# Another order of the attention prelude: four places for probabilities, and row reciprocals formed for two units at once

## The chip, the cores and the metric

The kernel runs on one core of a Trainium2 chip. The metric is the device time in microseconds (us), the median over several executions. The core has five engines that run their own instruction queues and meet only at semaphores: TensorE (PE in the profile, its weight loads apart as PEld), VectorE (DVE), ScalarE (ACT), GpSimd (POOL) and SyncE (SP), which issues the DMA transfers here.

## What is computed

The reference runs three layers behind each other, in fp32.

```python
scores = scale * np.matmul(q, k.transpose(0, 1, 3, 2))       # (2, 8, 576, 64)
mask = (rel >= 0) & (rel < 64)                               # causal window of 64
scores = np.where(mask, scores, -1e9)
attn = np.exp(scores - np.max(scores, axis=-1, keepdims=True))
attn = attn / (np.sum(attn, axis=-1, keepdims=True) + 1e-09)
x = np.matmul(attn, v)                                       # -> (1152, 512)
h = x @ w_in                                                 # (1152, 2048)
x = (np.maximum(h, 0.0) + np.log1p(np.exp(-np.abs(h)))) @ w_out
for e in range(4):                                           # gated by domain_probs
    out += p[:, e:e + 1] * (np.maximum(x @ w1[e], 0.0) @ w2[e])
```

## The kernel before

**Precision.** Every product of the two MLPs is made of three matmuls on values split in a high and a low part (`xy_hi`, `xy_lo`, `wa_hi`, `wa_lo`, and so on). The high part is a rounded copy, the low part the difference, and both have to be formed by ScalarE, VectorE or GpSimd before TensorE can read them.

**Units.** The attention is cut into 24 units of 192 queries for one pair of heads; two units share one load, called a group. For each unit u, TensorE forms scores (`scores`, L969, three products of 128x128), VectorE adds the mask and takes the row maxima (`masked_scores`, L660), ScalarE takes the exponentials with their row sums (`softmax_exp`, L475), VectorE adds an epsilon and takes the reciprocals (`row_inverse`, L669 and L671), somebody multiplies (`normalise_first` on VectorE, L676, three operations; `normalise` on GpSimd, L417, one), TensorE transposes (`transpose_probs`, L982), ScalarE copies the transpose out of PSUM (`copy_pT`, L484), TensorE weighs the values (`weigh_values`, L995), and ScalarE and VectorE split the result into `xy_hi` (`x_high`, L491) and `xy_lo` (`x_low`, L684).

**Prelude and steps.** The first ten units (`SCORED = 10`) go ahead of the first MLP in a prelude; the first eight give the first 384 tokens, all that the first up product needs. Then the first MLP runs in 48 steps of one tile of 128 hidden columns: an up product (L1008), softplus on ScalarE, VectorE and GpSimd (L499 to L516, L692 to L711, and L424, `lost`), and a down product three steps later (`LAG = 3`, L1028). Each of the first 14 steps carries one more unit of attention along. Behind that the experts follow, in 8 halves, each with seven block products in place of eight (L1059) and with token products (L1072).

**Order.** All is written out by hand: each engine's program is a fixed list, and it waits for counts of semaphores. TensorE's list in the prelude is this, with two further units and four slices of up products behind it (`start_up`):

```python
            scores(0)
            scores(1)
            scores(2)
            transpose_probs(0)
            for j in range(2, UPC - 1):
                scores(j + 1)
                weigh_values(j - 2)
                transpose_probs(j - 1)
            scores(UPC)
            weigh_values(UPC - 3)
            transpose_probs(UPC - 2)
            start_up(0, 0)
```

`UPC` is 8. Read in a row: scores 5, weighing 2, transpose 3, scores 6, weighing 3, transpose 4, and so on. `scores(u)` also waits for the maxima of unit u-2, whose PSUM bank it takes; `transpose_probs(u)` waits for the normalisation of u.

**Weights.** The up weights of the first five tiles are cast by VectorE in the prelude (`up_high`, L834, by the table `FIRST_SPLIT`), and GpSimd forms the low parts in halves (`up_low_half`, L428). The first tile of the down weights is cast by ScalarE (`split_down(0, 0)`, L467) and split by GpSimd (`down_low_half`, L435). Later tiles go by `LATE_SPLIT` and the loops.

## Time and profile before

| | |
|---|---|
| median of 3 runs | 633.1 us (633.09 to 633.54) |
| profiled execution: time, span | 633.1 us, 631.3 us |
| TensorE busy | 622.5 us, 99% of the span |
| VectorE, ScalarE, GpSimd busy | 388.4, 276.3, 87.1 us |
| chain that ended last | PE 95%, DVE 2%, DMA 1%, ACT 1% |
| granted TensorE clock | 1.000 |

The profile is one execution. The busy share of TensorE is over all 631.3 us; the change lies in the first 50, where the attention prelude stands and TensorE has its waits. The chain that ended last is followed back from the last instruction, at each step to what released it.

### The profile page before, as it was taken

How to read it: one execution, taken by the hardware profiler on the slowest of the kernel's cores; microseconds unless marked ns; L12 is line 12 of the kernel's file. 1: busy time of each engine (PE TensorE's matmuls, PEld its weight loads, DVE VectorE, ACT ScalarE, POOL GpSimd, SP SyncE). 2: the span in 40 equal slices, each digit the busy share in tenths (PEclk: the TensorE clock that was granted, in tenths of full speed). 3: DMA queues.
4: the chain of work that ended last, by engine and by line, in shares of the span. 5: the costliest groups of instructions: out<-in, count | busy, mean ns of one | idle time of the engine just before them, and what ended most of it. 6: DMA issues, size and time to landing. Idle time of an engine off the chain costs nothing.

```text
span 631.3 us, 10131 instructions
## 1 busy us (share of the span) xinstructions
PE 622.5 (99%) x3880; PEld 578.8 (92%) x3880; DVE 388.4 (62%) x868; ACT 276.3 (44%) x635; POOL 87.1 (14%) x85
## 2 busy tenths in 40 slices
PE   8989999999999999999999999999999999999997
PEld 7889999999999999998998988988988988988986
DVE  5887665577646588887267277276276376376342
ACT  5887765556545465552342342332332432432410
POOL 2553333323332332000000000000000000000000
PEclk9999999999999999999999999999999999999999
DMA  8905130023200011023103103003003004000012
GB/s 325 385 26 200 69 134 1 33 101 134 67 2 0 2 34 34 1 67 101 35 0 101 34 1 103 31 1 108 27 1 124 11 1 132 3 0 1 2 51 100
DMA packets 11584, 40.78 MB, mean 65 GB/s; under 512 B 2320, under 2 KB 2320, under 8 KB 10256
## 3 DMA queue, kind: packets, MB, share of 16 engines
q1 hardware_dynamic: 11536, 40.13, 18.0%
q8 instruction: 31, 0.51, 0.4%
q14 instruction: 17, 0.14, 0.1%
HBM read 37.77 MB, written 2.36 MB: 64 GB/s over the span
## 4 chain that ended last, share of the span: by engine, by line
PE 95%; DVE 2%; DMA 1%; ACT 1%; issue 0%; SPq 0%
PE banks L1072 31%; PE banks L1059 28%; PE banks L1008 16%; PE banks L1028 16%; PE banks L969 2%; DMA unit_in<-in_units 1%; PE banks L995 1%; PE banks L982 1%; DVE prob L676 1%; DVE prob L660 0%; ACT prob L475 0%; DVE xy_lo L684 0%; DVE wa_hi L834 0%; DVE rinv L671 0%; SPq L322 0%
## 5 line engine op out<-in xcount | busy, mean ns | idle before, releaser
L1072 PE MATMUL banks<-wb_hi,ehid_hi 128*128 128x512 f32 x288 | 112.1, 389 | 0.0
L1072 PE MATMUL banks<-wb_lo,ehid_hi 128*128 128x512 f32 x288 | 112.1, 389 | 0.0
L1072 PE MATMUL banks<-wb_hi,ehid_lo 128*128 128x512 f32 x288 | 112.0, 389 | 0.0
L424 POOL TENSOR_TENSOR sp_c<-sp_e,sp_c 128x384 f32<-128x384 f32 x48 | 64.1, 1336 | 135.4 <-DVE sp_c L692 135.4
L826 DVE SCALAR_TENSOR_TENSOR part<-banks,gate,part 128x512 f32<-128x512 f32 x63 | 47.3, 751 | 55.9 <-PE banks L1072 55.9
L1059 PE MATMUL banks<-T_lo,aop_hi 128*128 128x288 f32 x256 | 75.6, 295 | 0.0
L1059 PE MATMUL banks<-T_hi,aop_lo 128*128 128x288 f32 x256 | 75.6, 295 | 0.0
L1059 PE MATMUL banks<-T_hi,aop_hi 128*128 128x288 f32 x256 | 75.3, 294 | 0.0
L1008 PE MATMUL banks<-xy_hi,wa_hi 128*128 128x384 f32 x192 | 66.3, 345 | 0.0
L1028 PE MATMUL banks<-hid_hi,wb_hi 128*128 128x384 f32 x192 | 65.8, 343 | 0.1
L1072 PEld LDWEIGHTS banks<-wb_hi,ehid_lo 128*128 128x128 f32 x288 | 54.1, 188 | 11.3
L1028 PE MATMUL banks<-hid_hi,wb_lo 128*128 128x384 f32 x192 | 64.3, 335 | 0.0
L1028 PE MATMUL banks<-hid_lo,wb_hi 128*128 128x384 f32 x192 | 64.3, 335 | 0.0
L1008 PE MATMUL banks<-xy_hi,wa_lo 128*128 128x384 f32 x192 | 64.2, 335 | 0.0
L1008 PE MATMUL banks<-xy_lo,wa_hi 128*128 128x384 f32 x192 | 64.2, 334 | 0.0
L1072 PEld LDWEIGHTS banks<-wb_hi,ehid_hi 128*128 128x128 f32 x288 | 54.1, 188 | 11.0
L1072 PEld LDWEIGHTS banks<-wb_lo,ehid_hi 128*128 128x128 f32 x288 | 54.1, 188 | 10.9
L499 ACT ACTIVATE sp_e<-banks 128x384 f32<-128x384 f32 x48 | 23.5, 489 | 76.1 <-PE banks L1008 76.1
L1059 PE MATMUL banks<-B_hi,aop_lo 128*128 128x288 f32 x192 | 56.7, 295 | 0.0
L1059 PE MATMUL banks<-B_lo,aop_hi 128*128 128x288 f32 x192 | 56.6, 295 | 0.0
L1059 PE MATMUL banks<-B_hi,aop_hi 128*128 128x288 f32 x192 | 56.4, 294 | 0.0
L547 ACT ACTIVATE kept<-banks 128x576 f32<-128x576 f32 x16 | 10.4, 650 | 90.9 <-PE banks L1059 90.9
(98 smaller groups left out, 1235.3 us busy)
## 6 DMA issues: line engine op xcount, KB each, us to landing
unit_in<-in_units SPq DMA_DIRECT2D x8, 1024.0 KB, 7.5
raw_a<-in_w SPq DMA_DIRECT2D x16, 512.0 KB, 3.3
raw_b<-in_w SPq DMA_DIRECT2D x16, 512.0 KB, 3.3
raw_a<-in_w_in SPq DMA_DIRECT2D x8, 512.0 KB, 5.5
raw_b<-in_w_out SPq DMA_DIRECT2D x8, 512.0 KB, 4.1
out_dram<-part SPq DMA_DIRECT2D x9, 256.0 KB, 2.0
part<-in_units SPq DMA_DIRECT2D x2, 1024.0 KB, 12.8
unit_in<-in_units SPq DMA_DIRECT2D x2, 384.0 KB, 6.5
```

What stands on the lines that cost most here:

```text
L424: pool.tensor_tensor(sp_c[:, s, :], sp_e[:, s, :], sp_c[:, s, :], ALU.subtract).then_inc(lost_done, 1)
L499: act.activation(sp_e[:, s, :], up_bank(i - 1)[:, 0:CH], ACT.Abs).then_inc(abs_done, 1)
L547: act.activation(kept[i][:, :, :], Z[i], ACT.Copy).then_inc(p1_copied, 1)
L676: m = dve.tensor_scalar(prob[:, u % 3, w, :], prob[:, u % 3, w, :], rinv[:, u % 3, w:w + 1], None, ALU.mult)
L826: dve.scalar_tensor_tensor(out=acc[:, T, :], in0=TOKEN_BANKS[T], scalar=gate[:, T, e:e + 1], in1=acc[:, T, :], op0=ALU.mult, op1=ALU.add). ...
L969: m = pe.matmul(score_bank(u)[:, P * w:P * w + P], q_slots[s][:, u % 2, w, :], k_slots[s][:, u % 2, WIN * w:WIN * w + P], start=True, stop ...
L982: m = pe.transpose(pT_bank(u)[:, P * w:P * w + P], prob[:, u % 3, w, :], ident[:, :])
L995: m = pe.matmul(o_bank(u)[D * h:D * h + D, WIN * w:WIN * w + WIN], v_slots[s][:, w, c:c + D], probT[:, u % 2, w, WIN * h:WIN * h + WIN], s ...
L1008: m = pe.matmul(bank[:, 0:CH], wa[a][:, f, k, :], xy[x][:, c, k, :], start=(k == 0 and i == 0), stop=(k == KT - 1 and i == 2))
L1028: m = pe.matmul(sums[t][:, 0:CH], wb[a][:, f, P * t:P * t + P], hid[x][:, f, :], start=(f == 0 and i == 0), stop=(f == FT - 1 and i == 2))
L1059: m = pe.matmul(into[:, s, :], aop[a][:, i, row, k, :], bop[name][b][:, k, HC * s:HC * s + HC], start=(fresh and k == 0 and j == 0), stop= ...
L1072: m = pe.matmul(TOKEN_BANKS[T], ehid[x][:, i, P * T:P * T + P], wb[a][:, f, :], start=(i == 0 and j == 0), stop=(i == 3 and j == 2))
```

## The change

The arrays `prob`, `negmax`, `rowsum` and `rinv` get four places instead of three (`DEEP = 4`), at new addresses. A new function, `pair_inverse`, does the epsilon and the reciprocal for two units whose places lie side by side. The prelude's order on VectorE is another one, with the scores of two further units masked ahead of each pair; TensorE's program stays as it is. The group of units 4 and 5 is loaded in two transfers, queries and keys first. Unit 10 is normalised by GpSimd instead of VectorE, with its exponentials ahead of the first logarithm on ScalarE. The cast of the fifth tile of up weights, the splits by `LATE_SPLIT` and the split of the first tile of down weights come later.

```diff
-SPLIT_GROUPS = 2
+SPLIT_GROUPS = 3
+DEEP = 4
...
-        FIRST_SPLIT = {3: 0, 4: 1, 5: 2, 6: 3, 9: 4}
-        LATE_SPLIT = {1: 5, 3: 6, 4: 7}
+        FIRST_SPLIT = {3: 0, 4: 1, 5: 2, 6: 3}
+        LATE_SPLIT = {3: 5, 4: 6, 5: 7}
...
             first_values(0)
+            first_queries_keys(2)
             first_values(1)
-            attention_inputs(2)
+            first_values(2)
...
-            for i in range(len(FIRST_SPLIT) - 1):
+            for i in range(len(FIRST_SPLIT)):
                 pool.wait_ge(wa_hi, i + 1)
                 up_low_half(i // 2, i % 2)
-            for i, unit in zip(range(len(FIRST_SPLIT) - 1, 2 * len(FIRST_SPLIT)), (7, 8, 8, 9, 9, 9)):
+            for i, unit in zip(range(len(FIRST_SPLIT), 2 * len(FIRST_SPLIT)), (7, 8, 8, 9)):
                 pool.wait_ge(norm_done, unit + 1)
-                if i == 8:
+                up_low_half(i // 2, i % 2)
+            for k in range(STEPS):
+                lost(k // FT, k % FT)
+                if k < N_UNITS - SCORED:
+                    normalise(k + SCORED)
+                if k == 1:
+                    pool.wait_ge(wa_hi, len(FIRST_SPLIT) + 1)
+                    up_low_half(len(FIRST_SPLIT), 0)
+                    up_low_half(len(FIRST_SPLIT), 1)
+                if k == 2:
                     pool.wait_ge(wb_hi, 1)
                     down_low_half(0)
                     down_low_half(1)
-                    pool.wait_ge(wa_hi, 5)
-                up_low_half(i // 2, i % 2)
-            for k in range(STEPS):
-                lost(k // FT, k % FT)
-                if 0 < k < N_UNITS - SCORED:
-                    normalise(k + SCORED)
...
+                softmax_exp(j)
                 if j == SCORED - 1:
                     x_high(UPC - 1)
-                softmax_exp(j)
-            split_down(0, 0)
...
+                if k == 0:
+                    softmax_exp(SCORED)
                 logarithm(n, f)
...
+                if k == 1:
+                    split_down(0, 0)
...
-                if u >= 3:
-                    dve.wait_ge(pT_done, u - 2)
+                if u >= DEEP:
+                    dve.wait_ge(pT_done, u - DEEP + 1)
...
+            def pair_inverse(u):
+                dve.wait_ge(exp_done, u + 2)
+                s = slice(u % DEEP, u % DEEP + 2)
+                dve.tensor_scalar(rowsum[:, s, :], rowsum[:, s, :], EPS, None, ALU.add).then_inc(eps_done, 2)
+                dve.wait_ge(eps_done, u + 2)
+                dve.reciprocal(rinv[:, s, :], rowsum[:, s, :]).then_inc(rinv_done, 2)
...
-            for j in range(2, SCORED):
-                if j + 1 < SCORED:
-                    masked_scores(j + 1)
-                if j >= 3:
+            masked_scores(3)
+            for j in range(2, SCORED, 2):
+                if j + 2 < SCORED:
+                    masked_scores(j + 2)
+                if j >= 4:
                     x_low(j - 3)
-                if j == SCORED - 1:
-                    x_low(UPC - 1)
-                row_inverse(j)
+                pair_inverse(j)
                 normalise_first(j)
                 if j in FIRST_SPLIT:
                     up_high(FIRST_SPLIT[j])
+                if j + 3 < SCORED:
+                    masked_scores(j + 3)
+                x_low(j - 2)
+                normalise_first(j + 1)
+                if j + 1 in FIRST_SPLIT:
+                    up_high(FIRST_SPLIT[j + 1])
+            x_low(UPC - 1)
...
-                    row_inverse(k + SCORED)
-                    if k == 0:
-                        normalise_first(SCORED)
+                    if k > 0:
+                        row_inverse(k + SCORED)
...
+                if k == 0:
+                    up_high(len(FIRST_SPLIT))
```

On VectorE, in the middle of the prelude, this stood before: the normalisation of unit 3 (L676), a cast of weights (L834), the masked scores of unit 5 (L660, as ISA rows), the low part of unit 1 (L684), then the reciprocals (L669, L671) and the normalisation of unit 4. In brackets are the semaphores that an instruction waits for.

```order
L676 TENSOR_SCALAR prob<-prob,rinv 128x128 [waits rinv_done]
L676 TENSOR_SCALAR prob<-prob,rinv 128x128 x2
L834 CAST wa_hi<-raw_a 128x512 [waits raw_a_in0]
L660 ISA prob,negmax<-banks,mask 128x128 [waits pT_done,score_done]
L660 ISA negmax 128x1
L660 ISA prob,negmax<-banks,mask 128x128
...
L684 TENSOR_TENSOR xy_lo<-banks,xy_hi 128x192 [waits x_hi]
L669 TENSOR_SCALAR rowsum<-rowsum 128x3 [waits exp_done]
L671 RECIPROCAL rinv<-rowsum 128x3 [waits eps_done]
L676 TENSOR_SCALAR prob<-prob,rinv 128x128 [waits rinv_done]
```

Now there stand: the reciprocals of units 2 and 3 together (L684, L686), the normalisation of unit 2 (L691), the masked scores of unit 5 (L668), the low part of unit 0 (L699), the normalisation of unit 3, and a cast (L849).

```order
L684 TENSOR_SCALAR rowsum<-rowsum 128x6 [waits exp_done]
L686 RECIPROCAL rinv<-rowsum 128x6 [waits eps_done]
L691 TENSOR_SCALAR prob<-prob,rinv 128x128 [waits rinv_done]
L691 TENSOR_SCALAR prob<-prob,rinv 128x128 x2
L668 ISA prob,negmax<-banks,mask 128x128 [waits pT_done,score_done]
L668 ISA negmax 128x1
L668 ISA prob,negmax<-banks,mask 128x128
...
L699 TENSOR_TENSOR xy_lo<-banks,xy_hi 128x192 [waits x_hi]
L691 TENSOR_SCALAR prob<-prob,rinv 128x128 [waits rinv_done]
L691 TENSOR_SCALAR prob<-prob,rinv 128x128 x2
L849 CAST wa_hi<-raw_a 128x512 [waits raw_a_in0]
```

Between two normalisations there now stand the masked scores of a unit that is three ahead of the first of them, where before they were two ahead.

On GpSimd, around the end of the prelude, this stood before: the halves of up weights, the halves of down weights, two more halves, and then the steps' work (L424 `lost`, L417 `normalise`).

```order
L428 TENSOR_TENSOR wa_lo<-raw_a,wa_hi 128x256 [waits norm_done] x4
L435 TENSOR_TENSOR wb_lo<-raw_b,wb_hi 128x256 [waits wb_hi,norm_done]
L435 TENSOR_TENSOR wb_lo<-raw_b,wb_hi 128x256
L428 TENSOR_TENSOR wa_lo<-raw_a,wa_hi 128x256 [waits wa_hi]
L428 TENSOR_TENSOR wa_lo<-raw_a,wa_hi 128x256 [waits norm_done]
L424 TENSOR_TENSOR sp_c<-sp_e,sp_c 128x384 [waits rnd_done] x2
L417 TENSOR_TENSOR prob<-prob,rinv 128x384 [waits rinv_done]
```

Now the rows are these (L426 is `lost`, L419 `normalise`, L430 the up weights, L437 the down weights):

```order
L430 TENSOR_TENSOR wa_lo<-raw_a,wa_hi 128x256 [waits norm_done] x4
L426 TENSOR_TENSOR sp_c<-sp_e,sp_c 128x384 [waits rnd_done]
L419 TENSOR_TENSOR prob<-prob,rinv 128x384 [waits rinv_done]
L426 TENSOR_TENSOR sp_c<-sp_e,sp_c 128x384 [waits rnd_done]
L419 TENSOR_TENSOR prob<-prob,rinv 128x384 [waits rinv_done]
L430 TENSOR_TENSOR wa_lo<-raw_a,wa_hi 128x256 [waits wa_hi]
L430 TENSOR_TENSOR wa_lo<-raw_a,wa_hi 128x256
L426 TENSOR_TENSOR sp_c<-sp_e,sp_c 128x384 [waits rnd_done]
L419 TENSOR_TENSOR prob<-prob,rinv 128x384 [waits rinv_done]
L437 TENSOR_TENSOR wb_lo<-raw_b,wb_hi 128x256 [waits wb_hi]
L437 TENSOR_TENSOR wb_lo<-raw_b,wb_hi 128x256
```

The down weights moved behind the normalisations of units 10, 11 and 12; the fifth tile of up weights moved behind that of unit 11.

## Rows read from the trace of the kernel before

**Rows 1.** Windows: stretch, busy time (count) by engine, clock, DMA share, GB/s.

```profile
12.00:22.00 10.00, 9.06 (x106) 7.39 (x106) 9.30 (x56) 8.77 (x39) 2.19 (x4) 1.00 1.02 420
38.00:60.00 22.00, 22.00 (x164) 20.92 (x164) 17.28 (x66) 17.73 (x57) 8.72 (x9) 1.00 0.25 91
```

**Rows 2.** Timeline of VectorE, one round: start, duration, what [idle before].

```profile
19.60 0.28 DVE L660 CUSTOM_DVE_ANT_0 prob<-banks,mask 128x128 f32<-128x128 f32 x1
...
20.23 0.35 DVE L684 TENSOR_TENSOR xy_lo<-banks,xy_hi 128x192 fp32r<-128x192 f32 x1
20.50 0.16 DVE L669 TENSOR_SCALAR rowsum<-rowsum 128x3 f32<-128x3 f32 x1
...
20.91 0.68 DVE L676 TENSOR_SCALAR prob<-prob,rinv 128x128 f32<-128x128 f32 x3
...
21.83 0.28 DVE L660 CUSTOM_DVE_ANT_0 prob<-banks,mask 128x128 f32<-128x128 f32 x1
```

**Rows 3.** Timeline of TensorE in the prelude.

```profile
4.63 2.40 PE L969 MATMUL banks<-unit_in 128*128 128x128 f32 x12
...
11.91 0.94 PE L969 MATMUL banks<-unit_in 128*128 128x128 f32 x6 [0.53 <-DMA unit_in<-in_units]
...
13.28 0.55 PE L982 MATMUL banks<-ident,prob 128*128 128x128 f32 x3
13.66 0.83 PE L969 MATMUL banks<-unit_in 128*128 128x128 f32 x6
...
20.05 0.94 PE L969 MATMUL banks<-part 128*128 128x128 f32 x6
...
21.64 0.55 PE L982 MATMUL banks<-ident,prob 128*128 128x128 f32 x3 [0.15 <-DVE prob L676]
21.95 0.42 PE L1008 MATMUL banks<-xy_hi,wa_hi 128*128 128x384 f32 x1
...
22.56 0.83 PE L969 MATMUL banks<-part 128*128 128x128 f32 x6
```

**Rows 4.** Timeline of TensorE from the last transposes to the first down product.

```profile
26.72 0.49 PE L982 MATMUL banks<-ident,prob 128*128 128x128 f32 x3
...
28.11 0.83 PE L969 MATMUL banks<-unit_in 128*128 128x128 f32 x6
...
33.49 0.55 PE L982 MATMUL banks<-ident,prob 128*128 128x128 f32 x3 [1.17 <-DVE prob L676]
...
37.24 0.57 PE L995 MATMUL banks<-probT,unit_in 128*64 128x64 f32 x12 [0.44 <-issue]
...
40.84 0.42 PE L1028 MATMUL banks<-hid_hi,wb_hi 128*128 128x384 f32 x1
```

**Rows 5.** Timelines of ScalarE, VectorE and GpSimd around the prelude's end.

```profile
11.82 0.40 ACT L475 ACTIVATE prob<-prob,negmax 128x128 f32<-128x128 f32 x1
...
22.23 0.49 ACT L484 ACTIVATE probT<-banks 128x384 f32<-128x384 f32 x1 [0.36 <-PE banks L982]
22.61 0.39 ACT L475 ACTIVATE prob<-prob,negmax 128x128 f32<-128x128 f32 x1
...
25.80 1.43 POOL L428 TENSOR_TENSOR wa_lo<-raw_a,wa_hi 128x256 fp32r<-128x256 f32 x2 [1.17 <-DVE prob L676]
...
28.98 0.29 DVE L660 CUSTOM_DVE_ANT_0 prob<-banks,mask 128x128 f32<-128x128 f32 x1 [0.25 <-PE banks L969]
...
29.28 1.55 POOL L435 TENSOR_TENSOR wb_lo<-raw_b,wb_hi 128x256 fp32r<-128x256 f32 x2
...
30.03 0.39 ACT L475 ACTIVATE prob<-prob,negmax 128x128 f32<-128x128 f32 x1
...
31.31 0.23 DVE L669 TENSOR_SCALAR rowsum<-rowsum 128x3 f32<-128x3 f32 x1 [0.35 <-ACT prob L475]
...
31.79 1.65 DVE L676 TENSOR_SCALAR prob<-prob,rinv 128x128 f32<-128x128 f32 x3
...
40.91 1.07 POOL L417 TENSOR_TENSOR prob<-prob,rinv 128x384 f32<-128x384 f32 x1 [0.31 <-DVE rinv L671]
```

More of the change, by code:

```diff
@@ L76, in two_stage_mlp_after_window_attention @@
         probs_at = 174080 + 4 * SLOTS * SLOT
-        prob = sb("prob", probs_at, [P, 3, 3, P])
-        probT = sb("probT", probs_at + 4608, [P, 2, 3, P])
-        mask = sb("mask", probs_at + 7680, [P, 2, P])
-        ident = sb("ident", probs_at + 8704, [P, P])
-        warm = sb("warm", probs_at + 9216, [P, P])
-        negmax = sb("negmax", 211456, [P, 3, 3])
-        rowsum = sb("rowsum", 211520, [P, 3, 3])
-        rinv = sb("rinv", 211584, [P, 3, 3])
+        prob = sb("prob", probs_at, [P, DEEP, 3, P])
+        probT = sb("probT", probs_at + 6144, [P, 2, 3, P])
+        mask = sb("mask", probs_at + 9216, [P, 2, P])
+        ident = sb("ident", probs_at + 10240, [P, P])
+        warm = sb("warm", probs_at + 10752, [P, P])
+        negmax = sb("negmax", 211456, [P, DEEP, 3])
+        rowsum = sb("rowsum", 211520, [P, DEEP, 3])
+        rinv = sb("rinv", 211584, [P, DEEP, 3])
         gate = sb("gate", 211648, [P, NCH * TT, NE])
@@ L415, in normalise @@
                 pool.wait_ge(rinv_done, u + 1)
-                p = prob[:, u % 3, :, :]
-                pool.tensor_tensor(p, p, rinv[:, u % 3, :].rearrange("p (w o) -> p w o", o=1).to_broadcast([P, 3, P]),
+                p = prob[:, u % DEEP, :, :]
+                pool.tensor_tensor(p, p, rinv[:, u % DEEP, :].rearrange("p (w o) -> p w o", o=1).to_broadcast([P, 3, P]),
                                    ALU.mult).then_inc(norm_done, 1)
@@ L474, in softmax_exp @@
                         act.wait_ge(negmax_done, u + 1)
-                    e = act.activation(prob[:, u % 3, w, :], prob[:, u % 3, w, :], ACT.Exp,
-                                       bias=negmax[:, u % 3, w:w + 1], scale=-1.0,
-                                       accum_out=rowsum[:, u % 3, w:w + 1])
+                    e = act.activation(prob[:, u % DEEP, w, :], prob[:, u % DEEP, w, :], ACT.Exp,
+                                       bias=negmax[:, u % DEEP, w:w + 1], scale=-1.0,
+                                       accum_out=rowsum[:, u % DEEP, w:w + 1])
                 e.then_inc(exp_done, 1)
@@ L586, in _ @@
                     x_high(k + WEIGHED)
-                if k < N_UNITS - SCORED:
+                if 0 < k < N_UNITS - SCORED:
                     softmax_exp(k + SCORED)
+                if k == 1:
+                    split_down(0, 0)
                 if LAG <= k < N_UNITS - WEIGHED:
@@ L668, in row_inverse @@
                 dve.wait_ge(exp_done, u + 1)
-                dve.tensor_scalar(rowsum[:, u % 3, :], rowsum[:, u % 3, :], EPS, None, ALU.add).then_inc(eps_done, 1)
+                dve.tensor_scalar(rowsum[:, u % DEEP, :], rowsum[:, u % DEEP, :], EPS, None, ALU.add).then_inc(eps_done, 1)
                 dve.wait_ge(eps_done, u + 1)
-                dve.reciprocal(rinv[:, u % 3, :], rowsum[:, u % 3, :]).then_inc(rinv_done, 1)
+                dve.reciprocal(rinv[:, u % DEEP, :], rowsum[:, u % DEEP, :]).then_inc(rinv_done, 1)
+            def pair_inverse(u):
[4 more added lines that the diff above has]
+                dve.reciprocal(rinv[:, s, :], rowsum[:, s, :]).then_inc(rinv_done, 2)
             def normalise_first(u):
@@ L876, in _ @@
                 activation(n, f)
+                if k == 0:
+                    up_high(len(FIRST_SPLIT))
                 if n >= 1 and f == LAG - 1:
@@ L981, in transpose_probs @@
                 for w in range(3):
-                    m = pe.transpose(pT_bank(u)[:, P * w:P * w + P], prob[:, u % 3, w, :], ident[:, :])
+                    m = pe.transpose(pT_bank(u)[:, P * w:P * w + P], prob[:, u % DEEP, w, :], ident[:, :])
                 m.then_inc(pT_done, 1)
```

7 lines of the change are left out of this document (4 added, 3 removed).

## The prediction

> **What bounds the kernel now.** I read the busy shares first, then the chain that ended last, then the timelines of the first 45 us engine by engine. From 38 us on TensorE is busy in the whole stretch, 22.00 of 22.00 us [rows 1], and the chain of the whole run is nearly all TensorE. No edit takes a matmul away, so the time is decided by how late TensorE's program stands at 40 us. In this text unit u has scores s(u), masked maxima ms(u), exponentials exp(u), the row reciprocals, normalisation n(u), transpose T(u) and weighing w(u).
>
> In the stretch before 22 us VectorE is the engine that sets the pace: 9.30 of 10.00 us busy, with ScalarE at 8.77 [rows 1]. One round of VectorE, from ms(7) at 19.60 to ms(8) at 21.83, takes 2.23 us [rows 2]: ms 0.63, x_low 0.27, the two small operations before the normalisation 0.41, the rest n and one cast of weights. TensorE is one unit ahead of it: n(6) stands at 20.91 and ms(8), which comes next, reads scores that TensorE began at 20.05, before n(6) began [rows 2, 3]. So VectorE never waits for what its own n has just released. That lead is what the argument turns on.
>
> Three waits of TensorE stand outside this rhythm: 0.53 us for the data of s(4) at 11.91 [rows 3], 1.17 us for n(10) at 33.49, and 0.44 us ahead of w(10) at 37.24 [rows 4].
>
> **The change part by part.**
>
> *The order on VectorE.* TensorE's program is not touched: s(j+3) stands behind T(j). VectorE's order before was n(j), ms(j+2), n(j+1). Now it is n(j), ms(j+3), n(j+1). So from j=2 to 6 VectorE releases n(j), waits until TensorE has transposed it, then until it has formed the next scores, and only then may do n(j+1). The round becomes a chain over two engines:
> - n(j) to T(j): 20.91 to 21.64, 0.73 [rows 2, 3]
> - T to the scores behind it: 13.28 to 13.66, 0.38 [rows 3]
> - scores to ms: 28.11 to 28.98, 0.87 [rows 4, 5]
> - ms 0.63 and x_low 0.27 [rows 2]
>
> Sum 2.88 us from n(even) to n(odd), against 2.23. A cast of weights lies in the wait and costs nothing.
>
> *The paired reciprocals.* One pair of small operations for two units saves 0.41 us in every second round [rows 2], but the pair now waits for the exponentials of the later unit. ScalarE does exp(j+1) behind the copy of T(j-1), so from n(odd) to n(even) a second chain runs: 0.73 to T, 0.59 to the copy (21.64 to 22.23), 0.38 to exp, 1.28 from exp to the first small operation (30.03 to 31.31), and 0.41 [rows 2, 3, 5]. Sum 3.39 us, more than the 3.29 of the first chain with 0.41 added. The saving is not on the path.
>
> *Four places and the earlier load of group 2.* Both let s(4) and ms(4) go earlier. s(4) need no longer wait until 11.91, but pair(2) waits for exp(3), which began at 11.82 [rows 5]: 11.82 + 1.28 + 0.41 gives n(2) at 13.51. In the trace T(2) stood at 13.28 [rows 3]; now it is at 14.24. The earlier data gains nothing, since exp(3) is now late.
>
> *The prelude step by step.* n(3) = 13.51 + 2.88 = 16.39; n(4) +3.39 = 19.78; n(5) 22.66; n(6) 26.05. T(6) at 26.78; one step of the up product stands between T(6) and s(9), so that piece is 0.92 (21.64 to 22.56 [rows 3]): s(9) 27.70, n(7) 29.47, T(7) 30.20. Then copy, exp(9), pair(8): n(8) = 30.20 + 0.59 + 0.38 + 1.28 + 0.41 = 32.86, T(8) = 33.59. Before it stood at 26.72 [rows 4]: **+6.9**.
>
> Behind it n(9) comes after n(8) (0.68) and x_low (0.27), at 33.81; x_low(7) follows at 34.49 and is read 0.35 later by the fourth slice of the first up product, which takes 0.61 (21.95 to 22.56 [rows 3]). s(10) would be at 35.45 against 28.11: **+0.4** more.
>
> n(9) meets GpSimd. GpSimd's two half splits began at 25.80 and last 1.43 [rows 5]; they wait for n(8), and before, VectorE reached n(9) only when they were over. Now n(9) follows within 1 us. The three operations of n took 0.68 alone [rows 2] and 1.65 beside GpSimd [rows 5], so this costs between 0 and 0.97; since the halves cover all of n(9) I take 0.97: **+1.0**. The Trainium skill ("SBUF — State Buffer", section "SBUF: two separate sides") says that VectorE and GpSimd share one port pair as an exclusive lock, so that the loser waits out the other's instruction. By that rule n(9) would end with the halves at about 35.1, 0.6 later than alone instead of 1.0; the measured 1.65 is used.
>
> *Unit 10 on GpSimd and its exponentials ahead of the logarithm.* This takes away the 1.65 us and the 1.17 us wait. From s(10) to T(10) it took 28.11 to 33.49, 5.38 us [rows 4]. Now: 0.87 to ms, about 0.75 to exp (the 0.63 and the hand-over), 1.28 and 0.41, about 1.07 on GpSimd (the row at 40.91 [rows 5]) and 0.15 for two hand-overs: 4.5 us. **-0.9**. Of the 0.44 us ahead of w(10) I take half as gone, **-0.2**; the bounds are 0 and 0.44.
>
> *The low half of the first down weights on GpSimd.* Before, it ran at 29.28 (1.55 us [rows 5]) in time that GpSimd had free, long before the first down product at 40.84 [rows 4]. Now it stands behind the normalisation of unit 12. That one began at 40.91 and took 1.07 [rows 5]: with the split behind it the low half is there at 43.53, 2.7 us after TensorE wants it. The relation of unit 12 to TensorE's program stays about the same, because both hang on the second up product. I take **+2.5**, bounds 1.6 and 3. The split of the fifth tile ahead of it (two halves like those at 25.80, 1.43 us [rows 5]) fits in GpSimd's waits. Nothing of this comes back, for TensorE has no idle time behind 38 us [rows 1] into which lateness could sink.
>
> *At no cost:* the cast of the fifth tile and the late splits, which move one step or two later and are wanted a step after that; the longer queue of loads, with one transfer more by 0.4 us of issue; the new addresses.
>
> **Sum**: 6.9 + 0.4 + 1.0 - 0.9 - 0.2 + 2.5 = 9.7. Two of the terms use 0.68 for n where the next instruction may start some 0.1 us earlier, so I take 9.5. The profiled run was 633.1, with a span of 631.3, and equals the median; so 642.6, with a span near 640.8.
>
> **The rivals.**
> - *TensorE's clock falls to its lower level.* In a round of 3.1 us TensorE has 0.38 + 0.83 [rows 3] and about 0.5 for the weighing, 1.7 us of work, where before it had as much in 2.23. The granted clock was 1.00 in both stretches of [rows 1], with a wait of 1.17 us [rows 4] between them. At the start, however, 12 matmuls of scores took 2.40 us [rows 3], 0.2 each, where six took 0.83 later, overlap included. T and s at that pace add about 1 us to each of six rounds: 642.6 + 6 = 648.6. The gaps of the new order are about 1.2 us each, no longer than those seen; what speaks for this rival is that they come in every round. The Trainium skill ("TensorE: Matmul & The Clock Gate", section "What's actually happening") says that activity releases a throttle which is the resting state. The waits in this trace did not bring it back. Chance 0.10.
> - *The low half is in time* (unit 12 gets ahead of TensorE by more than I think, since ScalarE and VectorE have leisure while TensorE waits). Then the 2.5 is gone: 640.1. Chance 0.12.
> - *The chain over two engines is shorter than its parts*, because hand-overs overlap, and n(9) meets no contention: five rounds at 0.2 less, and 1.0: 640.6 with the stall, 638.1 without. Chance 0.06.
> - *The other side: VectorE stays the bound*, that is, the scores that it wants are there when n(j) is over. The price: 0.2 us less in six rounds, 0.4 us of data wait, and 1.1 us behind unit 10 gives 2.7 less, and if the low half is then late by 2.5, no change; if not, 630.4. It decides once s(j+3) ends before n(j) does, which needs the scores ahead of T(j) in TensorE's program; they are not. Chance 0.03, half of it within 0.2%.
>
> **How the numbers follow.** My forecast has 0.67, with a range of its own from 640.6 (no contention, a stall of 1.6) to 644.2 (stall of 3, rounds 0.2 longer). Something unforeseen has 0.02. All cases but the last rival lie above 634.4, which is 0.2% over 633.1 and about what a measurement of this kernel can tell from no change. So slower 0.96, same 0.02, faster 0.02. The range reaches down to the cases without the stall and up to the low clock: 638.0 to 648.0.
>
> **What the profile after would show.** In the timeline VectorE waits for TensorE's scores ahead of nearly every ms from ms(5) to ms(9), about 1 us each; T(6) at 26 to 27 and T(8) at 33 to 34; the small operations on 128x6 elements waiting for exp; n(9) near 1.6 us; T(10) some 4.5 us after s(10); and TensorE waiting 2 us or more for wb_lo at the first down product. If T(6) stands near 21.6, my reading of the order is wrong. If TensorE does not wait for wb_lo, the last term is. If the granted clock falls below 1.00, the first rival has come true.

## The result and the profile after

The changed kernel takes **648.8 us** (median of 6 runs, 645.42 to 650.01), the kernel before, run beside it, 633.3 us (6 runs, 633.09 to 634.21). The ratio is 1.0238, with a 95% interval of 1.0223 to 1.0253: 15.5 us slower. The forecast was 642.6, with 648.0 as the top of its range. The direction was right. The size was that of the rival with a chance of 0.10, for which the prediction had worked out 648.6.

The profiled execution took 649.0 us. Two lines of its page (the span, and the granted clock in 40 slices of the span; before it was 9 in each):

```profile
span 647.2 us, 10128 instructions
...
PEclk9598999999999999999999999999999999999999
```

The second slice, about 16 to 32 us, has 0.5. The view of windows says more (columns as in [rows 1]: busy time and count of PE, PEld, DVE, ACT, POOL, then the granted clock):

```profile
12.00:17.00 5.00, 2.09 (x23) 1.50 (x22) 2.86 (x19) 3.06 (x15) 0.00 (x0) 0.85 1.04 427
...
15.00:15.50 0.50, 0.50 (x7) 0.50 (x6) 0.00 (x0) 0.37 (x1) 0.00 (x0) 1.00 0.97 393
15.50:16.00 0.50, 0.37 (x3) 0.07 (x1) 0.09 (x1) 0.50 (x4) 0.00 (x0) 0.51 1.13 459
...
17.00:29.00 12.00, 9.14 (x63) 7.93 (x63) 5.35 (x31) 5.90 (x24) 2.18 (x3) 0.50 0.75 283
...
30.00:56.00 26.00, 19.10 (x172) 16.91 (x169) 18.36 (x76) 18.20 (x64) 14.38 (x16) 1.00 0.33 102
56.00:60.00 4.00, 4.00 (x24) 3.45 (x23) 0.18 (x1) 0.54 (x2) 0.85 (x2) 0.57 0.01 4
```

From 12 to 17 us TensorE had work for 2.09 of 5 us, where before it had 9.06 of 10 [rows 1]. It waited 1.78 us ahead of T(2), worked again from 14.54 on, and at about 15.5 its clock fell to the lower of its two levels, 1.2 GHz. There it stood until about 29.2, and again for some 3.4 us from 56.4 on. TensorE's timeline, to be read beside [rows 3] and [rows 4]:

```profile
14.54 0.55 PE L1006 MATMUL banks<-ident,prob 128*128 128x128 f32 x3 [1.78 <-DVE prob L691]
...
17.05 0.91 PE L1019 MATMUL banks<-probT,unit_in 128*64 128x64 f32 x12 [1.18 <-DVE xy_lo L699]
17.89 0.90 PE L1006 MATMUL banks<-ident,prob 128*128 128x128 f32 x3
18.58 1.49 PE L993 MATMUL banks<-part 128*128 128x128 f32 x6
...
37.79 0.55 PE L1006 MATMUL banks<-ident,prob 128*128 128x128 f32 x3 [0.58 <-DVE prob L691]
...
45.01 0.55 PE L1006 MATMUL banks<-ident,prob 128*128 128x128 f32 x3
...
48.55 0.57 PE L1019 MATMUL banks<-probT,unit_in 128*64 128x64 f32 x12 [0.21 <-issue]
55.35 0.41 PE L1052 MATMUL banks<-hid_hi,wb_hi 128*128 128x384 f32 x1 [2.93 <-POOL wb_lo L437]
...
58.50 0.91 PE L1019 MATMUL banks<-probT,unit_in 128*64 128x64 f32 x12
```

T(2) is at 14.54, T(8) at 37.79 (26.72 before), T(10) at 45.01, the first down product at 55.35 (40.84 before). Six matmuls of scores take 1.49 us at 18.58 where they took 0.83 to 0.94, and the weighing of unit 11, at 58.50, again 0.91 where it has 0.57. Three waits stand here that did not exist before: 2.93 us for `wb_lo`, which was expected, and two that were not, 1.78 us ahead of T(2) and 1.18 us ahead of a weighing, for `xy_lo`. Weighing u takes the bank of unit u-2, and `x_low`(u-2) now comes behind the ms that VectorE waits for. This last wait comes five times by the view of waits, 5.9 us in all.

VectorE's timeline, beside [rows 2]:

```profile
13.81 0.68 DVE L691 TENSOR_SCALAR prob<-prob,rinv 128x128 f32<-128x128 f32 x3
15.91 0.29 DVE L668 CUSTOM_DVE_ANT_0 prob<-banks,mask 128x128 f32<-128x128 f32 x1 [1.42 <-PE banks L993]
...
16.82 0.67 DVE L691 TENSOR_SCALAR prob<-prob,rinv 128x128 f32<-128x128 f32 x3
...
20.11 0.29 DVE L668 CUSTOM_DVE_ANT_0 prob<-banks,mask 128x128 f32<-128x128 f32 x1 [2.29 <-PE banks L993]
...
21.51 0.68 DVE L691 TENSOR_SCALAR prob<-prob,rinv 128x128 f32<-128x128 f32 x3
...
25.37 0.67 DVE L691 TENSOR_SCALAR prob<-prob,rinv 128x128 f32<-128x128 f32 x3
...
30.06 0.68 DVE L691 TENSOR_SCALAR prob<-prob,rinv 128x128 f32<-128x128 f32 x3
...
33.49 0.67 DVE L691 TENSOR_SCALAR prob<-prob,rinv 128x128 f32<-128x128 f32 x3
...
36.55 0.17 DVE L684 TENSOR_SCALAR rowsum<-rowsum 128x6 f32<-128x6 f32 x1 [2.13 <-ACT prob L480]
...
37.05 0.68 DVE L691 TENSOR_SCALAR prob<-prob,rinv 128x128 f32<-128x128 f32 x3
...
37.91 1.60 DVE L691 TENSOR_SCALAR prob<-prob,rinv 128x128 f32<-128x128 f32 x3
```

The seven normalisations from 13.81 to 37.05 can be laid over the forecast step by step (us):

| round | forecast | measured | clock |
|---|---|---|---|
| n(2) stands at | 13.51 | 13.81 | |
| n(2) to n(3) | 2.88 | 3.01 | full, lower from 15.5 us on |
| n(3) to n(4) | 3.39 | 4.69 | lower |
| n(4) to n(5) | 2.88 | 3.86 | lower |
| n(5) to n(6) | 3.39 | 4.69 | lower |
| n(6) to n(7) | 3.42 | 3.43 | full |
| n(7) to n(8) | 3.39 | 3.56 | full |

The two rounds at the full clock throughout came out as the chains said, within 0.17 us. The three at the lower level took 3.6 us more than forecast, 1.2 each.

GpSimd's timeline around the last wait, beside the row at 40.91 of [rows 5]:

```profile
52.22 1.07 POOL L419 TENSOR_TENSOR prob<-prob,rinv 128x384 f32<-128x384 f32 x1 [0.31 <-DVE rinv L679]
53.25 1.84 POOL L437 TENSOR_TENSOR wb_lo<-raw_b,wb_hi 128x256 fp32r<-128x256 f32 x2
```

The split stands behind the normalisation of unit 12, as the order said; with 1.84 us in place of 1.55 it ends at 55.09, and TensorE goes on at 55.35.

### The profile page after: what moved, and what is told of

It is laid out like the page before. It is cut to its first block, busy times and chain, and to the rows that moved or that the text cites. A ratio compares the mean times of both kernels' runs of the same rounds, so it can differ in the third digit from the quotient of the medians.

```text
span 647.2 us, 10128 instructions
## 1 busy us (share of the span) xinstructions
PE 627.4 (97%) x3880; PEld 582.9 (90%) x3880; DVE 387.2 (60%) x857; ACT 277.3 (43%) x635; POOL 88.0 (14%) x86
## 4 chain that ended last, share of the span: by engine, by line
PE 93%; DVE 2%; ACT 2%; DMA 1%; issue 1%; POOL 0%; SPq 0%; DVEq 0%; ACTq 0%
PE banks L1096 30%; PE banks L1083 28%; PE banks L1052 16%; PE banks L1032 15%; PE banks L993 2%; PE banks L1019 1%; PE banks L1006 1%; DMA unit_in<-in_units 1%; DVE prob L668 1%; DVE prob L691 1%; ACT prob L480 1%; DVE xy_lo L699 0%; POOL wb_lo L437 0%; ACT probT L489 0%; POOL prob L419 0%
## 5 line engine op out<-in xcount | busy, mean ns | idle before, releaser
L426 POOL TENSOR_TENSOR sp_c<-sp_e,sp_c 128x384 f32<-128x384 f32 x48 | 64.1, 1336 | 139.3 <-DVE sp_c L707 139.3
## 6 DMA issues: line engine op xcount, KB each, us to landing
part<-in_units SPq DMA_DIRECT2D x2, 1024.0 KB, 12.6
```

Source lines behind the costliest of these rows:

```text
L426: pool.tensor_tensor(sp_c[:, s, :], sp_e[:, s, :], sp_c[:, s, :], ALU.subtract).then_inc(lost_done, 1)
```

## The experiments

The open questions: how much is the clock and how much are the chains; which of the chains counts; what the tail of the change gives and costs. All ratios are against the kernel before, with their 95% intervals.

**1. TensorE kept awake.** Products of a zero tile, 128x128, stand in TensorE's waits in the prelude. They write to a bank that is written anew behind them. Six stand ahead of T(2), four each ahead of the weighings of units 2 to 6.

```diff
+            def fill(bank, n):
+                for _ in range(n):
+                    pe.matmul(bank[:, 0:P], warm[:, :], warm[:, :], start=True, stop=True)
...
             for j in range(2, UPC - 1):
                 scores(j + 1)
+                if j >= 4:
+                    fill(ps[0], 4)
                 weigh_values(j - 2)
+                if j == 3:
+                    fill(ps[0], 6)
                 transpose_probs(j - 1)
             scores(UPC)
+            fill(ps[0], 4)
             weigh_values(UPC - 3)
...
             scores(UPC + 1)
+            fill(ps[1], 4)
             weigh_values(UPC - 2)
```

> The changed kernel, with fp32 products of the zero tile (4 to 6 at a time, about 0.2 us each, into a PSUM bank that is free there) put into the waits of TensorE's prelude: ahead of the weighings of units 2 to 6 and of the transpose of unit 2. Nothing else moves. Theory (the clock's lower level is a cost of its own on top of the chain over two engines): the granted clock stays 1.00 from 12 to 30 us, the transpose of unit 8 stands at 33.5 to 34.5 us instead of 37.8, and the time falls by 3.3 to 4.3 us, to 644.5 to 645.5. The wait for the low half of the down weights stays, near 2.9 us. Rival (the fallen clock is only a sign of the waits and lies in their shadow): the clock is 1.00 and the time stays within 0.7 us of 648.8. Second rival (such products do not count as activity): clock 0.5 as before, time as before or longer.

Measured: 645.89 us, 1.0195 (1.0174 to 1.0216), 2.9 less than the changed kernel. Windows and TensorE's timeline of this kernel:

```profile
12.00:17.00 5.00, 4.46 (x47) 3.96 (x48) 3.04 (x20) 2.98 (x14) 0.00 (x0) 1.00 1.04 425
17.00:29.00 12.00, 9.95 (x112) 9.06 (x111) 7.29 (x40) 7.29 (x29) 2.93 (x4) 1.00 0.73 281
```

```profile
14.47 0.55 PE L1006 MATMUL banks<-ident,prob 128*128 128x128 f32 x3 [0.24 <-DVE prob L691]
...
20.92 0.55 PE L1006 MATMUL banks<-ident,prob 128*128 128x128 f32 x3 [0.60 <-DVE prob L691]
...
27.37 0.55 PE L1006 MATMUL banks<-ident,prob 128*128 128x128 f32 x3 [0.60 <-DVE prob L691]
...
34.35 0.55 PE L1006 MATMUL banks<-ident,prob 128*128 128x128 f32 x3 [0.58 <-DVE prob L691]
...
51.91 0.66 PE L1052 MATMUL banks<-hid_hi,wb_hi 128*128 128x384 f32 x1 [2.95 <-POOL wb_lo L437]
```

The clock stays full in the prelude, and T(8) comes at 34.35 in place of 37.79. So the lower level cost 3.4 us there, and the chains alone cost 34.35 - 26.72 = 7.6 us. Two rounds take 6.45 us (14.47 to 20.92 to 27.37), forecast 2.88 + 3.39 = 6.27. The wait for `wb_lo` is untouched, and the clock still falls at it: here inside the wait, at about 51.4 us, so that the first down product already takes 0.66 us where it has 0.42 at the full clock. The time, 645.9, lies 0.4 us above the range that was expected.

**2. The low half of the first down weights back at its old place** (the cast and the split ahead of the first logarithms).

```diff
+            pool.wait_ge(wb_hi, 1)
+            down_low_half(0)
+            down_low_half(1)
             for k in range(STEPS):
...
-                if k == 2:
-                    pool.wait_ge(wb_hi, 1)
-                    down_low_half(0)
-                    down_low_half(1)
...
+            split_down(0, 0)
             for k in range(STEPS):
...
-                if k == 1:
-                    split_down(0, 0)
```

> The changed kernel, with the first tile of down weights cast and split where it was before the change (ahead of the steps on ScalarE and GpSimd). Theory: TensorE's 2.93 us wait at the first down product goes, and with it the second fall of the clock (56.3 to 59.8 us, about 1.3 us); the time is 4.0 to 4.4 us less, 644.4 to 644.8. Rival (another operand is late there too, for GpSimd now begins the first softplus later): a wait of 1 us or more stays, and the time falls by less than 3 us.

Measured: 642.04 us, 1.0139 (1.0124 to 1.0154), 6.8 less. TensorE waits no longer at the first down product, which began at 50.01. More than expected went, since the clock also stood low for a shorter time in the prelude of the profiled execution: 0.83 from 12 to 22 us and 1.00 from 22 on, with T(8) at 35.92, although the programs are the same up to there. So the median alone doesn't give the price of the wait; experiment 7 does.

**3. The scores ahead of the transpose in TensorE's program.** This is the condition that the prediction named for its last rival.

```diff
+            scores(3)
             for j in range(2, UPC - 1):
-                scores(j + 1)
+                scores(j + 2)
                 weigh_values(j - 2)
                 transpose_probs(j - 1)
-            scores(UPC)
+            scores(UPC + 1)
...
-            scores(UPC + 1)
```

> The changed kernel, with TensorE's prelude in an order that fits VectorE's: the scores of unit j+3 ahead of the transpose of unit j. Theory (the loss lies in the chain from the normalisation over the transpose to the next scores): the waits of VectorE for scores go, the odd steps fall to about 1.5 us, the even ones stay at 3.4 since the pair still waits for the later unit's exponentials; the transpose of unit 8 stands near 29.3 us instead of 37.8 (26.7 before the change), the clock stays 1.00 in the prelude, and the time is 639.5 to 641. Rival (pairing, not the order, is what costs): the even steps are at 3.4 and the odd ones too, and the time stays above 645.

Measured: 645.31 us, 1.0192 (1.0176 to 1.0208). That is 3.5 us less, where 8 to 9 were expected. The odd rounds did become short (15.05 to 17.21, 2.16 us); the even ones did not. The timelines of TensorE and VectorE of this kernel:

```profile
17.21 0.55 PE L1006 MATMUL banks<-ident,prob 128*128 128x128 f32 x3
...
20.77 0.55 PE L1006 MATMUL banks<-ident,prob 128*128 128x128 f32 x3 [1.82 <-DVE prob L691]
```

```profile
19.54 0.17 DVE L684 TENSOR_SCALAR rowsum<-rowsum 128x6 f32<-128x6 f32 x1 [1.73 <-ACT prob L480]
```

The first small operation of the pair waits 1.73 us for the exponentials of the later unit: 3.56 us from T(3) to T(4), forecast 3.39. This chain was expected. What fell short: T(2) came at 15.05, the odd rounds took 2.16 us where about 1.5 was expected, and the clock fell all the same (0.61 from 22 to 26 us), so T(8) stands at 32.24 in place of 29.3. The clock fell once more inside the wait for `wb_lo`, at about 49.0.

**4. Single reciprocals**, the order otherwise that of the change.

```diff
-                pair_inverse(j)
+                row_inverse(j)
                 normalise_first(j)
...
                 x_low(j - 2)
+                row_inverse(j + 1)
                 normalise_first(j + 1)
```

> The changed kernel with single reciprocals in place of the pair, each ahead of its own unit's normalisation; the order of the masked scores stays. With the chain over TensorE left, a round is 0.73 + 0.38 + 0.87 + 0.63 + 0.27 + 0.41 = 3.3 us, paired it was 2.9 and 3.4. Theory (two separate chains hold the prelude, over the next scores and over the later unit's exponentials, and either alone holds most of it): little gain up to unit 7, then about 2 us, since unit 8 no longer waits for the exponentials of unit 9; the time is 645.5 to 647.5 with the clock low as in the changed kernel. Rival (the pair alone costs nearly all): 642 or less. Rival (the order alone): 648 to 649.5.

Measured: 646.23 us, 1.02 (1.0185 to 1.0215), 2.6 less. Its transposes at the full clock:

```profile
21.44 0.55 PE L1007 MATMUL banks<-ident,prob 128*128 128x128 f32 x3 [0.34 <-DVE prob L691]
...
24.75 0.55 PE L1007 MATMUL banks<-ident,prob 128*128 128x128 f32 x3 [0.34 <-DVE prob L691]
...
28.05 0.55 PE L1007 MATMUL banks<-ident,prob 128*128 128x128 f32 x3 [0.34 <-DVE prob L691]
```

Rounds of 3.31 and 3.30 us: the first chain, 2.88, with 0.41 for its own two small operations, is 3.29. Two such rounds, 6.61, against 6.45 with pairs: the pair saves 0.16 us in two rounds at one clock, and most of the gain in the median I read as clock: the profiled execution stood low for a shorter time (0.83 from 12 to 22 us, 1.00 from 22 to 30). The median is inside the range expected, but the 2 us looked for at unit 8 are not there: T(6) to T(8) takes 6.67 us, and 6.99 in the changed kernel.

**5. Both edits together** (3 and 4).

> The changed kernel with both taken away: single reciprocals, and TensorE's scores of unit j+3 ahead of the transpose of unit j. Theory (two chains, and each hides the other): only this one gets the prelude back, the transpose of unit 8 stands at 27 to 29 us, and the wait at the first down product (2.9 us) is what is left: 635.5 to 638. If it stays above 641, a third chain is there that I have not seen.

Measured: 638.28 us, 1.008 (1.0065 to 1.0095), 10.5 less, where the two alone took away 3.5 and 2.6. Each chain hides the other; with both gone T(8) is at 28.10. TensorE's timeline, and the window behind its wait:

```profile
15.53 0.94 PE L994 MATMUL banks<-part 128*128 128x128 f32 x6 [2.10 <-DMA part<-in_units]
...
44.77 0.41 PE L1053 MATMUL banks<-hid_hi,wb_hi 128*128 128x384 f32 x1 [2.94 <-POOL wb_lo L437]
...
48.22 0.89 PE L1020 MATMUL banks<-probT,unit_in 128*64 128x64 f32 x12
```

```profile
40.00:50.00 10.00, 7.05 (x43) 6.33 (x42) 5.16 (x19) 4.99 (x20) 5.95 (x7) 0.83 0.01 2
```

Now data is late: s(6) waits 2.10 us for its group, and behind this wait the clock did not fall. What is left is T(8) 1.4 us later than before, the wait for `wb_lo`, and a stretch at the lower level behind it (3.45 us from the down product to the weighing, 2.29 before). The median lies 0.3 us above the range that was expected.

**6. VectorE's order and single reciprocals of before**, all else changed.

> The changed kernel with VectorE's prelude (up to the last low part ahead of the steps) in the order of before and with single reciprocals; four places, the split load and all of the edits behind the prelude stay. Theory: the transpose of unit 8 is back at 26 to 27 us, unit 10 follows its scores in 4.5 us instead of 5.4, and what is left is the wait for the low half of the down weights, 2.5 to 3 us, with or without a fall of the clock behind it (1.3): 634.8 to 637. Rival (the edits behind the prelude lose by themselves only when the prelude is late): no wait there, 632 to 633.

Measured: 636.25 us, 1.0054 (1.0036 to 1.0072), 12.6 less than the changed kernel. T(8) is at 27.29. So VectorE's list and what follows from it are 12.6 of the 15.5 us. TensorE's timeline of this kernel shows what stays:

```profile
15.93 0.94 PE L987 MATMUL banks<-part 128*128 128x128 f32 x6 [1.41 <-DMA part<-in_units]
...
43.51 0.41 PE L1046 MATMUL banks<-hid_hi,wb_hi 128*128 128x384 f32 x1 [2.94 <-POOL wb_lo L437]
```

In this execution the clock did not fall behind the 2.94 us: the weighing follows at 45.76, 2.25 us later. It took 635.7 us; of the five executions the slowest took 638.5, with a mean clock of 0.995.

**7. The zero products and the early low half together** (1 and 2): the chains alone.

> The changed kernel with products of the zero tile in TensorE's prelude waits and with the early split of the first down weights, both at once: the clock and the late split taken away, the two chains left. Each alone gave 645.9 and 642.0. Theory (the clock falls once in the prelude and once behind the late split, so the two overlap in the first part only): the granted clock is 1.00 throughout, and what is left is the chains' own price, 7.5 to 8.5 us: 640.5 to 641.5. Rival (the clock cost nothing that the early split had not already given back): 642.0.

Measured: 640.97 us, 1.0117 (1.0101 to 1.0132), with T(8) at 34.31. Against the kernel before 7.7 us are left. From the table further down come 7.6 for the chains and 1.3 for n(9) and s(10), less 1.1 for unit 10, together 7.8. The clock was not at 1.00 throughout in every execution: in the profiled one, 641.55 us, it fell once more at about 36.8 and stood low until about 40; the three others had a mean of 1.00 and took 640.2 to 641.0. Against experiment 1 the wait for `wb_lo` and the lower clock at it are worth 4.9 us.

**8. Zero products in the wait for `wb_lo`** (ten, in the kernel of experiment 5).

```diff
+                if s == LAG:
+                    pe.wait_ge(x_lo, ALT_UNITS - 1)
+                    for _ in range(10):
+                        pe.matmul(ps[2][:, 0:P], warm[:, :], warm[:, :], start=True, stop=True)
```

> The version with single reciprocals and TensorE's scores ahead, late split of the down weights kept, and ten products of the zero tile (about 2.3 us) in TensorE's wait for it. Theory (the clock falls behind that wait and costs about 1.2 us of its own): granted clock 1.00 through 50 us, the stretch from the first down product to the next weighing back to 2.25 us from 3.45, 636.9 to 637.4 instead of 638.3. Rival (the fall is without price): 638.3.

Measured: 638.37 us, 1.0074 (1.0062 to 1.0086): in the median no change from 638.28, so the median decides nothing. TensorE's timeline of the profiled execution:

```profile
45.16 0.41 PE L1053 MATMUL banks<-hid_hi,wb_hi 128*128 128x384 f32 x1 [0.71 <-POOL wb_lo L437]
...
47.44 0.57 PE L1020 MATMUL banks<-probT,unit_in 128*64 128x64 f32 x12
```

Behind the filled wait the same piece takes 2.28 us, at the full clock, in place of 3.45. But single executions differ: two of five had a mean clock of 1.00 and took 637.3 us, three had 0.997 and took 638.4 to 639.4. The wait for data (2.08 us, ending at 15.79) remained, and in the profiled execution the clock stayed full behind it; whether it fell there in those three, as in experiment 12, no trace of them shows.

**9. Only the tail of the change on the kernel before**: unit 10 on GpSimd with its exponentials ahead of the logarithm, the low half of the down weights behind unit 10, the fifth tile behind unit 11, the late splits.

```diff
-                if 0 < k < N_UNITS - SCORED:
+                if k < N_UNITS - SCORED:
                     normalise(k + SCORED)
+                if k == 0:
+                    pool.wait_ge(wb_hi, 1)
+                    down_low_half(0)
+                    down_low_half(1)
...
+                if k == 0:
+                    softmax_exp(SCORED)
                 logarithm(n, f)
...
```

> The kernel before with only the edits behind the prelude: unit 10 normalised by GpSimd with its exponentials ahead of the first logarithm, the fifth tile's low half behind unit 11, the late splits moved; but the first down weights are cast early and split by GpSimd behind unit 10, not behind unit 12. Theory: the 1.17 us wait for unit 10 goes, s(10) to T(10) is 4.5 us instead of 5.4, and no wait at the first down product: 0.7 to 1.2 us faster than before, 632.0 to 632.5. Rival (the low part is late here too): same or slower.

Measured: 632.19 us (10 runs), 0.9979 (0.997 to 0.9989): 1.3 us less than the kernel before, whose 13 runs beside it have a median of 633.5 (interval 0.7 to 1.9). GpSimd's and TensorE's timelines of this kernel:

```profile
31.72 0.83 POOL L417 TENSOR_TENSOR prob<-prob,rinv 128x384 f32<-128x384 f32 x1 [0.43 <-DVE rinv L676]
32.51 1.96 POOL L435 TENSOR_TENSOR wb_lo<-raw_b,wb_hi 128x256 fp32r<-128x256 f32 x2
```

```profile
32.83 0.55 PE L988 MATMUL banks<-ident,prob 128*128 128x128 f32 x3
...
39.67 0.42 PE L1034 MATMUL banks<-hid_hi,wb_hi 128*128 128x384 f32 x1
```

T(10) comes at 32.83 without a wait (33.49 before [rows 4]), the down product at 39.67 (40.84), and the low half, behind unit 10 instead of unit 12, has been there for 5 us. From s(10) at 28.34 to T(10) it takes 4.49 us, and from T(10) to w(10) 3.23 where it had 3.75. This is not the changed kernel's tail exactly, in which the low half is late.

**10. Only the split load of group 2**, and **11. the load with the tail.**

```diff
-SPLIT_GROUPS = 2
+SPLIT_GROUPS = 3
...
+            first_queries_keys(2)
             first_values(1)
-            attention_inputs(2)
+            first_values(2)
```

> The kernel before with only the split load of units 4 and 5, queries and keys ahead of the values of the group before. Theory (VectorE has 0.4 us of idle time ahead of the masked scores of unit 4, but the data of units 8 and 9 lands at 20 us whatever is done in the front): the transpose of unit 8 moves by less than 0.4 us and the time stays within 0.3 us of the kernel before. Rival (the early data is worth what VectorE idled): 0.4 to 0.8 us faster.

> The kernel before with the edits behind the prelude (GpSimd normalises unit 10, first down weights split behind unit 10) and the split load together. Theory: as without the split load, 632.2; if the load pays for itself, 631.6 or less.

Measured: 633.33 us, 1.0001 (0.9993 to 1.001), and 632.44 us, 0.9984 (0.9975 to 0.9992), 11 runs each. The load changes nothing that can be measured, alone or with the tail. The two versions with the tail are the only ones that beat the kernel before.

**12. All that is behind, mended at once**: experiment 5 with the low half behind unit 10. It keeps the four places, the longer lead and the load.

> The changed kernel with single reciprocals, TensorE's scores ahead to fit, and the first down weights cast early and split behind unit 10: four places and the longer lead are kept. Theory (the prelude is then held by VectorE and by the loads that land at 20 us, and nothing waits for the split): 638.3 less the 2.9 us wait and the clock's fall behind it, 633.5 to 634.5; the fourth place buys nothing over 632.2. Rival (the longer lead pays once the two chains are gone): below 632.

Measured: 635.4 us, 1.0029 (1.0018 to 1.004). Neither chain is left, the first down product comes at 43.28 without a wait, and it is still 2 us slower than before, where 633.5 to 634.5 was expected. A window of the profiled execution, and TensorE's timeline ahead of it:

```profile
18.00:20.00 2.00, 2.00 (x16) 1.88 (x13) 1.84 (x11) 1.07 (x4) 0.01 (x1) 0.50 1.00 418
```

```profile
16.51 1.04 PE L993 MATMUL banks<-part 128*128 128x128 f32 x6 [2.12 <-DMA part<-in_units]
```

TensorE, with its longer lead, meets a group of inputs that has not landed and waits 2.12 us; 0.7 us after it has work again its clock falls, and T(8) stands at 29.90. In experiment 5 the same wait of 2.10 us left the clock full. Of seven runs the two with a mean clock of 1.00 took 634.3 and 634.6 us, those with 0.997 635.2 to 636.7. So even at the full clock the new order was about 1 us slower than the kernel before, and 2 us slower than the tail alone.

## Why the prediction was wrong

**The step that failed** is the cost of TensorE's clock, which the forecast put at nothing. The fall was a rival with a chance of 0.10, because "The gaps of the new order are about 1.2 us each, no longer than those seen", and the range ended at 648.0, below that rival's own 648.6. The clock fell twice, at 15.5 and at 56.4 us, and cost 3.4 and 1.4 us.

The premise was not true either. The wait ahead of T(2) is 1.78 us, the longest seen before was 1.17, and behind this wait the clock fell first. The working had it in its hands: it set T(2) at 14.24. In the trace of the kernel before, the weighing ahead of T(2) starts at 12.78 and takes 0.57; 0.53 us earlier, as the working had s(4), it ends at 12.8. That leaves a wait of 1.4 us, an estimate. It also forecast a stall of 2.5 us for the low half and asked nothing about the clock there, where it fell the second time. The work of a round was read well: 1.7 us of it in 3.1, and two rounds of experiment 2 at the full clock have waits of 1.17, 1.17 and 0.60 us in 6.45, ahead of the weighings and of every second transpose. But it compared one gap with one gap, and not the share of work, which fell from 9.06 of 10 us [rows 1] to 2.09 of 5.

The Trainium skill ("TensorE: Matmul & The Clock Gate", section "What's actually happening") calls throttled the resting state and activity what releases it. The trace agrees as far as experiment 1 goes: with zero products in the waits TensorE was busy for 4.46 of 5 us, and the clock stayed at 1.00. These products raise the share of work and shorten the waits at once (0.24 us ahead of T(2)), so which of the two decides is not shown. The length of one wait alone does not: behind 1.78 and 2.12 us (the changed kernel and experiment 12) the clock fell, behind 2.10 and 2.08 (experiments 5 and 8) it did not, and of the profiled executions that waited 2.93 to 2.98 us for `wb_lo` only that of experiment 6 kept the full clock.

The rival's price came out for the wrong sum. It had "about 1 us to each of six rounds", 6 us. Measured are 1.2 us in each of three rounds, 3.4 in the prelude by experiment 1, and 1.4 behind the wait for `wb_lo`: from the first down product to the third product of the next up tile it takes 4.69 us where it took 3.25. That makes 4.8; the rest came from two terms of the sum that were too small.

**The sum, term by term** (us, from the profiled executions, 633.1 and 649.0):

| term | forecast | measured | from |
|---|---|---|---|
| T(8) by the chains alone | +6.9 | +7.6 | experiment 1, T(8) at 34.35 |
| x_low, s(10), n(9) beside GpSimd | +1.4 | +1.3 | s(10) 12.4 later, T(8) 11.1 later |
| s(10) to T(10) | -0.9 | -0.9 | 4.49 us, forecast 4.5 |
| ahead of w(10) | -0.2 | -0.2 | the wait is 0.21 for 0.44 |
| late low half | +2.5 | +3.2 | see below |
| lower clock, prelude | 0 | +3.4 | 37.79 less 34.35 |
| lower clock behind the wait | 0 | +1.4 | 4.69 us for 3.25 |
| sum | 9.7 | 15.8 | profiled 15.9, medians 15.5 |

- *The chains over two engines*: right. In experiment 1, at the full clock, the rounds from T(2) to T(8) took 2.89, 3.56, 2.90, 3.55, 3.42 and 3.56 us for 2.88, 3.39, 2.88, 3.39, 3.42 and 3.39, and experiment 4 gave 3.30 for 3.29. The term is 0.7 too small: 0.17 in each of the three rounds with a pair, and 0.23 in T(2).
- *"The saving is not on the path"*: right, and too mild. Against single reciprocals the pair gains 0.16 us in two rounds while the first chain stands; once that is gone the pair itself is the bound: 7.0 us between experiments 3 and 5, clock included.
- *n(9) beside GpSimd*: 1.60 us for 1.65. Its first two operations took 0.71 and 0.77 us, and the last 0.27, as the timeline of the two engines shows:

```profile
37.81 0.73 POOL L430 TENSOR_TENSOR wa_lo<-raw_a,wa_hi 128x256 fp32r<-128x256 f32 x1 [2.84 <-DVE prob L691]
37.91 0.71 DVE L691 TENSOR_SCALAR prob<-prob,rinv 128x128 f32<-128x128 f32 x1
...
38.55 0.77 DVE L691 TENSOR_SCALAR prob<-prob,rinv 128x128 f32<-128x128 f32 x1
```

The first two operations each end some 0.1 us behind a half of GpSimd, and the third starts at about 39.2, when both halves are over; n(9) took 0.9 us more than alone. The Trainium skill ("SBUF — State Buffer", section "SBUF: two separate sides") has the two engines share a port pair as an exclusive lock, the other engine blocked for the whole instruction. The trace agrees in that VectorE goes on once a half is over, and not in full: an operation that began only then would end 0.27 us behind the half. The estimate of 0.6 us later in the prediction left out the third operation.

- *The late low half*: the mechanism was right, the size 0.7 short. 0.3 of it is the split, 1.84 us for 1.55; 0.26 is the hand-over from its end at 55.09 to the product at 55.35, which the working left out; 0.2 was taken off the 2.7 that it had worked out. The view of waits shows 2.93 of the 3.2 us. The rest is overlap that the wait ended: in [rows 4] the down product stands at 40.84, 0.58 behind the scores ahead of it, which last 0.83.
- *Four places and the earlier load at nothing*: by experiment 10 right for the load alone; the four places were not run alone. With TensorE's scores further ahead a wait for data of 2.1 us comes up (experiments 5 and 12), and one of 1.41 stands in experiment 6.
- *Unit 10 on GpSimd*: right, and the only gain found. In experiment 9 it is 1.3 us by the medians; its profiled execution has 0.9 from s(10) to T(10) and 0.5 to w(10), for the forecast's 0.9 and 0.2.
- *The last rival, VectorE still the bound*: rightly held low. Its condition, the scores ahead of T(j), was not sufficient; by experiments 3 to 5 it also needs single reciprocals.

Of the signs that were named, all came but two places: VectorE waits 1.42 to 2.29 us ahead of ms(5) to ms(9), the operations on 128x6 wait for exponentials, n(9) has 1.60, T(10) comes 4.5 us after s(10), and TensorE waits 2.93 us for `wb_lo`. T(6) stands at 30.80 and T(8) at 37.79, not at 26 to 27 and 33 to 34, because the clock fell; with the clock held, in experiment 1, they stand at 27.37 and 34.35.

Open stays what in a stretch of waits makes the clock fall, and why executions of one kernel differ in it (of the changed kernel six had mean clocks from 0.984 to 0.997 and took from 650.0 down to 645.4 us).

## What to carry to other kernels

When an edit makes a busy TensorE idle, list every new wait with its length, the first one and the ones that you forecast yourself too, add up the busy share by stage before and after, and give a lower clock a real chance where waits get longer or the share falls. Here waits of 1.8 to 3 us were followed by a fall in some executions and not in others. Before an operation is moved ahead on one engine, ask of each engine in the loop whether its list already has the input ready: a round that is a chain over two engines costs the sum of both, and of two such chains each hides what mending the other would bring, so try them together. Of a change in several parts run the parts alone: here one part, with the low half less far back, was worth 1.3 us, and stood beside others that cost 16.

## What was not expected of the hardware

- The clock fell in a wait or after it. In the changed kernel the matmuls of 384 columns behind the wait of 2.93 us took 0.33 us each, and from about 1 us later 0.52, until about 59.8. In experiments 1 and 3 it fell inside the like wait, 0.5 and 0.8 us before its end, and in experiment 6 not at all. It rose again at about 29.2 us in the changed kernel while TensorE was waiting.
- At the lower level TensorE was busy 9.14 of 12 us (17 to 29) and the clock stayed there. With the zero products it was busy 9.95 of 12 at the full level.
- Products of zeros held the clock: 1.00 from 12 to 29 us in experiment 1, where it fell without them.
- VectorE's operations on 128x128 in SBUF took 0.71 and 0.77 us beside GpSimd's halves, against 0.27 alone; GpSimd's two halves were no slower for it (1.42 us together). The two halves of `wb_lo` at 53.25 took 1.84, with VectorE's operations on 128x384 beside them, one of which took 1.08 us.
